# The 1e-9 of the softmax row sums, added by GpSimd instead of VectorE

**Profiler page.** How to read it: one execution, slowest core, us unless ns; L and a number is a source line. 1 busy time by engine, 2 the same in 40 slices (tenths; PEclk the granted TensorE clock), 3 DMA queues, 4 the chain that set the end, 5 groups by cost and what they waited for, 6 DMA issues and landing times.

```text
span 677.5 us, 12208 instructions
## 1 busy us (share of the span) xinstructions
PE 652.7 (96%) x4692; PEld 622.9 (92%) x4692; DVE 488.1 (72%) x966; ACT 358.6 (53%) x627; POOL 278.6 (41%) x227
## 2 busy tenths in 40 slices
PE   6899999999999998999999999999899999999997
PEld 5698888888898888999999999999899999999996
DVE  3798989998898983783433343335888888888886
ACT  3587878878797885431211122334544454445443
POOL 3878878787887457990000004774200000000000
PEclk8799999999999999999999999999899999999999
DMA  8656474635545003550000001332000010001001
GB/s 243 199 158 136 137 181 120 166 89 159 125 144 136 1 2 125 170 178 26 1 1 0 1 1 63 124 125 94 0 1 1 1 47 0 2 1 48 0 1 47
DMA packets 17626, 51.77 MB, mean 76 GB/s; under 512 B 2208, under 2 KB 3744, under 8 KB 17568
## 3 DMA queue, kind: packets, MB, share of 16 engines
q1 hardware_dynamic: 17568, 51.00, 26.3%
HBM read 32.11 MB, written 2.36 MB: 51 GB/s over the span
## 4 chain that ended last, share of the span: by engine, by line
PE 85%; DVE 6%; DMA 3%; POOL 2%; ACT 1%; issue 1%; SPq 1%; ACTq 0%; DVEq 0%
PE ps L778 28%; PE ps L805 28%; PE ps L723 12%; PE ps L751 11%; PE ps L736 5%; DVE prob L566 3%; DMA q_st<-q_raw 2%; DMA q_raw<-in_q_dram 1%; SPq L253 1%; DVE numer L634 1%; DMA w_raw<-in_w_dram 0%; POOL w_st L367 0%; POOL q_raw L322 0%; POOL prob L353 0%; DVE pT_lo L571 0%
## 5 line engine op out<-in xcount | busy, mean ns | idle before, releaser
L805 PE MATMUL ps<-g_hi,w_st 128*128 128x384 f32 x768 | 212.4, 337 | 6.7 <-DVE x_lo L662 2.8
L778 PE MATMUL ps<-x_hi,w_st 128*128 128x384 f32 x768 | 212.9, 338 | 0.0
L805 PEld LDWEIGHTS ps<-g_hi,w_st 128*128 128x128 f32 x768 | 141.0, 189 | 8.6 <-issue 3.1
L367 POOL TENSOR_TENSOR w_st<-w_raw,w_st 128x512 fp32r<-128x512 f32 x64 | 90.3, 1440 | 134.5 <-ACT w_st L455 134.5
L778 PEld LDWEIGHTS ps<-x_hi,w_st 128*128 128x128 f32 x768 | 140.7, 188 | 0.0
L778 PE MATMUL ps<-x_lo,w_st 128*128 128x384 f32 x384 | 129.9, 338 | 0.0
L805 PE MATMUL ps<-g_lo,w_st 128*128 128x384 f32 x384 | 129.2, 337 | 0.0
L566 DVE TENSOR_SCALAR_CACHE_REDUCE prob<-ps 128x1152 f32<-128x1152 f32 x72 | 97.6, 1356 | 22.9 <-PE ps L723 22.1
L723 PE MATMUL ps<-k_st,q_st 128*128 128x384 f32 x480 | 101.5, 350 | 11.2 <-DVE prob L566 7.8
L353 POOL TENSOR_SCALAR prob<-prob,recip 128x1152 f32<-128x1152 f32 x72 | 88.8, 1233 | 54.0 <-DVE recip L582 53.8
L571 DVE TENSOR_TENSOR pT_lo<-ps,pT_hi 128x640 fp32r<-128x640 f32 (+1 forms) x144 | 106.3, 751 | 2.6 <-ACT pT_hi L433 2.0
(11 more groups left out here) (56 smaller groups left out, 702.5 us busy)
## 6 DMA issues: line engine op xcount, KB each, us to landing
w_raw<-in_w_dram SPq DMA_DIRECT2D x32, 512.0 KB, 3.2
q_st<-q_raw SPq DMA_DIRECT2D x28, 288.0 KB, 4.8
v_raw<-in_v_dram SPq DMA_DIRECT2D x16, 288.0 KB, 4.9
q_raw<-in_q_dram SPq DMA_DIRECT2D x7, 576.0 KB, 4.5
k_raw<-in_k_dram SPq DMA_DIRECT2D x7, 576.0 KB, 6.2
k_st<-k_hi SPq DMA_DIRECT2D x14, 288.0 KB, 3.2
k_st<-k_raw SPq DMA_DIRECT2D x14, 288.0 KB, 4.0
out_dram<-y_out SPq DMA_DIRECT2D x12, 192.0 KB, 2.0
```

Of the source, the lines that this page charges most:

```text
L367: pool.tensor_tensor(w_slot(1, u % NF, c.start, c.stop), w_raw[:, u % NR, c], w_slot(0, u % NF, c.start, c.stop).bitcast(F32), ALU.subtract)\
L778: last = pe.matmul(up_bank(u), w_slot(a, ft, kt * P, kt * P + P), (x_hi, x_lo)[b][:, kt, tokens(bk)], start=(kt == 0 and n == 0), stop=(kt ...
L805: last = pe.matmul(down_bank(dt), w_slot(a, ft, DM + dt * P, DM + dt * P + P), (g_hi, g_lo)[b][:, u % NG, :], start=(ft == 0 and n == 0), ...
```

**Old kernel.**

- median of 3 runs: 678.39 us (676.33 to 678.95)
- the profiled execution, its own time: 679.3 us
- its span: 677.5 us
- TensorE matmul busy: 652.7 us (96%)
- VectorE busy: 488.1 us (72%)
- ScalarE busy: 358.6 us (53%)
- GpSimd busy: 278.6 us (41%)
- from 40 to 100 us: TensorE, VectorE, GpSimd busy: 59.49, 55.31, 47.55 us of 60
- from 280 to 677 us: TensorE, VectorE, GpSimd busy: 389.24, 256.33, 69.33 us of 397
- VectorE's add of 1e-9, 72 times, 128 x 1: 144 ns median
- VectorE's reciprocal, 72 times, 128 x 1: 153 ns median
- GpSimd's wait for that reciprocal (line 582), ahead of the normalisation: 53.8 us in 55 waits

**Computes.**

```python
def _attn_ref(q, k, v):
    q_pool = q.reshape(B, H, S // 2, 2, D).mean(axis=3)
    scores = scale * np.matmul(q_pool, k.transpose(0, 1, 3, 2))
    scores = scores - np.max(scores, axis=-1, keepdims=True)
    attn = np.exp(scores)
    attn = attn / (np.sum(attn, axis=-1, keepdims=True) + 1e-09)   # the change acts here
    return np.matmul(attn, v)
...
    x = moe(attn_out)     # h = x @ w_in; max(0.01 h, h) @ w_out
    return moe2(x)        # h = x @ w_in; h * tanh(log1p(exp(h))) @ w_out
```

**Modification.** The add of 1e-9 to the row sum of tile s - 1 leaves VectorE's order, where it stood between the two halves of the low parts, and enters GpSimd's order of the same step, behind the normalisation and the splits. It waits for the exponentials as before; VectorE's reciprocal waits for it by the same semaphore.

```diff
@@ gpsimd
+            def guard_sum(tile):
+                s = slice(tile % NS, tile % NS + 1)
+                pool.wait_ge(exp_done, tile + 1)
+                pool.tensor_scalar(rowsum[:, s], rowsum[:, s], 1.0, 1e-9, ALU.mult, ALU.add).then_inc(sum_guarded, 1)
...
                 if t == 8 and n >= 1:
                     lo_of_x(n - 1)
+                if 0 <= step - 1 < TILES:
+                    guard_sum(step - 1)
                 if step >= TILES + 2:
                     split_w_lo(step - TILES - 2)
@@ vector
-            def guard_sum(tile):
-                s = slice(tile % NS, tile % NS + 1)
-                dve.wait_ge(exp_done, tile + 1)
-                dve.tensor_scalar(rowsum[:, s], rowsum[:, s], 1e-9, None, ALU.add).then_inc(sum_guarded, 1)
...
                 for fill in fills[:1]:
                     lo_of_fill(fill)
-                if 0 <= step - 1 < TILES:
-                    guard_sum(step - 1)
                 for fill in fills[1:2]:
                     lo_of_fill(fill)
                 if 0 <= step - 1 < TILES:
                     reciprocal(step - 1)
```

**Estimate beforehand.** The prediction took TensorE, busy nearly all the time, to bound the attention stage. Start 2.7, third step 2 and sixth step 3.5 us, less about 1 us saved, gave 7 us more: 685.5 us, between 681 and 690 us.

**Effect.** New time over old: 1.019, so slower.

| | before | after |
|---|---|---|
| median | 677.64 us (676.33 to 678.95, 4 runs) | 690.39 us (689.6 to 691.87, 4 runs) |
| ratio | | 1.019, 95% interval 1.0165 to 1.0214 |
| profiled execution, its span | 679.3, 677.5 us | 689.6, 687.4 us |
| VectorE, GpSimd busy | 488.1, 278.6 us | 486.7, 292.4 us |
| start of the row maximum of the ninth tile | 40.25 us | 41.61 us |

The kernel is 12.75 us slower. The two traces differ by 9.9 us in span, and 9.97 us of that are there at the last row maximum: all of it is made in the attention stage.

What follows compares the result with a forecast made beforehand.

Steps and rivals of the forecast that it cites:

- the time off VectorE: Attention stage: 0.14 us per tile off VectorE, worth at most about 1.5 us, TensorE's wait for the row maximum.
- The way to a faster kernel: Attention stage: VectorE paces the 72 tiles, 72 times 0.14 us come off, 668 us; chance of over 0.5% faster 0.04.
- The third step of a pair: Step with two splits: reciprocal moves by 0.8 us, 0.5 us hidden, 0.3 us lost, six times: 2 us.
- The sixth step: Step where q is split: addition of halves late, TensorE's next values lose 0.5 us, seven times: 3.5 us.
- two steady terms: Attention stage's repeated losses: 2 us for the third step of a pair, 3.5 us for the sixth.
- the time saved: Attention stage: gain from the add leaving VectorE, entered in the sum as less about 1 us.
- The start: First tiles: GpSimd's split of k ends late, delaying the third row maximum and TensorE by 2.5 to 2.8 us.

**Why the prediction was right in its mechanism and too low in its size.**

**The main cause.** The kernel became 12.75 us slower (ratio 1.019) because VectorE's reciprocal, which stands ahead of other work in VectorE's fixed order, now waits for an add that GpSimd makes only behind its splits. In the third and the sixth of the nine steps of a pair of heads GpSimd makes two splits. There VectorE stands idle for about 1.05 us, the addition of the two halves of a finished group of values, which stands behind the reciprocal, is late, and TensorE waits 0.95 and 0.67 us for it before its next values: twelve waits from 40 to 250 us, 9.7 us, where there was none. (VectorE waits for the add in 23 of the 72 steps, 21.1 us in all; the time is lost only where TensorE waits in turn.) With the add put ahead of the splits, still on GpSimd, the kernel took 681.09 us against 678.65 us before. With the add ahead in those two steps of nine alone, and everything else as changed, the kernel took 683.01 us and the waits for the halves were gone; with it behind in those two alone, the kernel took 685.61 us and 8.5 us of waits were back. That is what shows the cause. The Trainium skill's page "PSUM — Partial Sum Buffer", section "Engine vs sequencer instructions", says that VectorE's and GpSimd's queues are strictly first in, first out; this trace agrees: the addition of halves, which does not read the reciprocal, starts only behind it, at 147.67 us behind the reciprocal at 147.47 us.

**Direction: right.** It was forecast that the time off VectorE is worth little and the new wait costs more. The first half holds to the letter: TensorE's wait for the row maximum is 1.5 us from 40 to 250 us before and after. And where the add stood ahead of the splits, with no wait of TensorE for the halves and 72 adds off VectorE, the kernel was not faster than before (681.09 against 678.65 us). The way to a faster kernel that the prediction named, that VectorE paces the 72 tiles and 72 times 0.14 us come off, to 668 us, falls with the same two figures.

**The third step of a pair: the step that failed.** The prediction moved the reciprocal by 0.8 us, took 0.5 us of it as hidden behind transposes and values, and counted 0.3 us. TensorE waited 0.95 us. Two things were missed. The reciprocal is late by 1.2 us, not 0.8: before, it ran 0.71 us ahead of the end of the second split (140.61 us against 141.32 us); after, it starts 0.30 us behind that end (147.47 us against 147.17 us), and GpSimd also enters this step 0.15 us later, since its normalisation in the step before waits for the reciprocal, which now waits for GpSimd's add. And 0.5 us is not hidden: the values of that step wait for the added halves just as those of the sixth step do, which the prediction had seen only there. Before, they began 0.34 us behind the end of that addition (141.48 us against 141.14 us); after, 0.14 us (148.16 us against 148.02 us). So 0.2 us is hidden, and the values come 1.0 us late.

**The sixth step: nearly right.** 0.5 us was forecast, seven times, for the step in which q is split; TensorE waited 0.67 us, six times.

**Taken together.** The forecast's two steady terms, for these two steps, were 5.5 us, less 1 us for the time saved, which was never saved. TensorE's waits there are 9.7 us. The row maxima show 8.6 us of steady loss from the ninth tile to the 63rd; it would be more, but the kernel before had itself waited at starts of pairs for the moved q (1.1 us of TensorE's waits), and after the change that wait is hidden in the delay.

**The start: right, once TensorE's clock is set aside.** 2.5 to 2.8 us were forecast, for GpSimd's split of k ending late. The third row maximum came 2.0 us later in the time of the trace, 2.55 us relative to the one before it, and by the ninth tile 1.36 us were left. TensorE's granted clock makes that difference: the fifth tile's scores took 3.44 us before and 2.32 us after, 1.12 us less, and without that the loss would be about 2.5 us, an estimate from these figures. With the add ahead of the splits in two steps alone, which leaves the start as changed, the same scores took 4.18 us and the ninth tile came 3.3 us late; less the 0.74 us of the clock that is 2.6 us.

**The range.** 681 to 690 us, with 685.5 us as the forecast, against 690.39 us: missed by 0.39 us. The third step's term is the largest that was too small. With the 0.95 us that was measured for it in place of 0.3, six times, the sum would have been 4 us higher, some 11 us instead of 7.

**A rival by the numbers.** That the add costs GpSimd 72 times 0.19 us, 13.7 us, comes closer to 12.75 us than the forecast did. A kernel with such an add on a spare column behind every step's splits, and VectorE's own add left in place, took 678.65 us against 678.11 us before, ratio 1.000 (0.9979 to 1.002). The two numbers are close by chance.

**What stays open.** With the add ahead of the splits, 2.4 us are left over the kernel before (ratio 1.0034, 1.0021 to 1.0048). The last row maximum comes 1.1 us later in its trace, 0.5 us of it made at the start, and 0.4 us more lies outside the span; the rest was not traced to a cause. With the addition of halves alone put ahead of the reciprocal the steady loss fell from 8.6 to 4.3 us; what would be left if VectorE took the row maximum ahead of it as well was not tried.

**What to carry to other kernels.**

A small operation moved to a less busy engine is priced by what that engine does in front of it and by what stands behind its reader, not by its duration: look up when the new engine is free in its longest steps, not in the mean, and which instructions the waiting engine holds back meanwhile. If it must be moved, put it ahead of the long work that nobody waits for. When something behind a blocked instruction is moved out of its way, expect the next one behind it to take over part of the loss.

**What the runs showed of the hardware.**

**A tile of 8 bytes among the others slowed the dense layers.** A kernel with 72 spare adds on GpSimd, on which nobody waits, needs a spare tile of 8 bytes in each partition. With that tile allocated ahead of the big tiles the kernel took 682.46 us (ratio to the kernel before 1.0053, 1.003 to 1.0076), with it behind them 678.65 us (1.000, 0.9979 to 1.002), the program being otherwise the same. The stretch from the last row maximum to the end was 432.5 us (680.7 less 248.18) in the first and 429.0 us (676.9 less 247.94) in the second; in the traces of the six kernels without the tile it was 427.3 to 430.3 us. Groups of the second products' matmuls from 300 to 470 us, at full granted clock in both, first with the tile among the others, then behind them:

```profile
L816 PE MATMUL ps<-g_hi,w_st 128*128 128x384 f32 x323 | 89.3, 337 | 0.0
```

```profile
L816 PE MATMUL ps<-g_hi,w_st 128*128 128x384 f32 x324 | 89.0, 335 | 0.0
```

The matmuls are 2 ns longer by their mean. In these 170 us, in which TensorE was busy throughout, it made 967 matmuls with the tile among the others and 973 or 974 in each of the other seven kernels; over 430 us that comes to about 2.6 us, an estimate from these counts. That fits operands that start at another place, but which tile's place it is was not tried.

**GpSimd's 128x1 add took 190 ns, VectorE's 144 ns.** From the end of the add at 147.44 us (147.25 and 0.19) the reciprocal on VectorE started 0.03 us later, and from the add's start to GpSimd's next normalisation at 147.73 us it was 0.48 us; it was 0.48 or 0.49 us in 42 of the 72 steps, and longer in the others, where the reciprocal came later. The Trainium skill's page "GPSIMD Engine Reference", section 3.1, gives VectorE about 156 ns to dispatch one instruction, and GpSimd two software hops where VectorE has one; the trace agrees in the order of the two, but the whole add took 144 ns on VectorE here, a little less than that figure.

**TensorE's granted clock at the start.** The fifth tile's scores, twelve matmuls, ran at about 24 to 31 us, and took 3.44 us before, 2.32 us after, and 4.18 us with the add ahead in two steps alone. TensorE in the timelines, in that order:

```profile
24.21 3.44 PE L723 MATMUL ps<-k_st,q_st 128*128 128x384 f32 x12 [0.38 <-DVE prob L566]
```

```profile
22.37 2.29 PE L723 MATMUL ps<-k_st,q_st 128*128 128x384 f32 x6 [4.00 <-DVE prob L573]
...
26.27 2.32 PE L723 MATMUL ps<-k_st,q_st 128*128 128x384 f32 x12 [0.50 <-DVE prob L573]
```

```profile
22.73 2.29 PE L725 MATMUL ps<-k_st,q_st 128*128 128x384 f32 x6 [4.11 <-DVE prob L575]
...
26.63 4.18 PE L725 MATMUL ps<-k_st,q_st 128*128 128x384 f32 x12 [0.46 <-DVE prob L575]
```

And the windows from 24 to 28 us (TensorE and weight load busy, VectorE, ScalarE, GpSimd, then the granted clock as a share of 2.4 GHz, the DMA share and GB/s), again before, after, and ahead in two steps:

```profile
24.00:28.00 4.00, 3.79 (x24) 3.56 (x26) 1.93 (x7) 1.87 (x4) 4.00 (x4) 0.68 0.75 169
```

```profile
24.00:28.00 4.00, 3.50 (x31) 2.95 (x30) 2.96 (x6) 2.42 (x4) 3.39 (x5) 0.80 0.70 147
```

```profile
24.00:28.00 4.00, 3.54 (x26) 2.95 (x25) 2.85 (x5) 2.27 (x4) 3.55 (x5) 0.50 0.74 168
```

The last two kernels had nearly the same idle time in front of the fourth tile's scores (4.00 and 4.11 us), and one had the fifth tile's scores at the full clock of 2.4 GHz (1.00 from 26.3 to 28.5 us), the other at half of it (0.50 from 26.7 to 30.7 us). So the step from half to full clock moved the start by 1.9 us (4.18 less 2.32) between two kernels that are alike up to there; why it came earlier in one is not shown. A difference of 1 or 2 us that is read from the start of one trace alone need not be a property of the kernel. The same holds for the dense layers: besides the last 20 us, seven of the eight traces have one stretch of lower clock there, from 250 to 280 us or from 470 to 490 us (0.86 from 470 to 480 us before, 0.83 from 260 to 270 us with the addition of halves ahead of the reciprocal). The eighth, with the add behind the splits in two steps alone, has none, and its stretch from the last row maximum to the end is the shortest of all, 427.3 us.
